# First pooling sum by an adding transfer, the shared tile in one part, and a reordered start of the expert stage

### What does this kernel compute?

```python
def _attn_ref(q, k, v):                       # [4, 8, 576, 64] each
    k_p = k.reshape(B, H, Sp, pool, D).mean(axis=3)      # pool = 8, Sp = 72
    v_p = v.reshape(B, H, Sp, pool, D).mean(axis=3)
    scores = scale * np.matmul(q, k_p.transpose(0, 1, 3, 2))
    scores = scores - np.max(scores, axis=-1, keepdims=True)
    attn = np.exp(scores)
    attn = attn / (np.sum(attn, axis=-1, keepdims=True) + 1e-09)
    return np.matmul(attn, v_p).astype(np.float32)

x = attention out, as [2304, 512]
x = _moe_ref(x, ...)     # noisy top 2 of 8 experts, 512 -> 1024 -> 512, weighted
out = _moe2_ref(x, ...)  # all of 4 experts, weighted by normalised domain_probs
```

### Which lines change?

- **Adding transfer.** `kv_raw` (three whole buffers) becomes `kv_half` (four half buffers). SP loads the first half of each K or V. For all but the first K, POOL then issues a transfer that adds the second half onto it. The first K's second half is loaded by SP into the fourth half buffer, and DVE adds it. The host lays K and V out so that a half is one contiguous run. A load now waits for the pooling four before it (load 3 for the first pooling).
- **DVE.** The second and the third sum stay on DVE, over contiguous halves.
- **Shared tile.** Scores of both halves are written side by side in the partitions of one bank pair, 64 query columns each; one maximum, one subtraction, one exponential. The values likewise, with one scaling.
- **Order of work.** ACT's high parts come after steps 3, 5, 7 and 9. All scatters of POOL stand between `low_first(1)` and `low_first(2)`. SP's four loads of expert 1 move behind the eight pad stores. ACT copies the first turned tile right after the first x load; the loads of tiles 1, 2 and 3 follow it, one before the first relu, one after it and one after the second tile's copy.

The diff, cut to its core:

```diff
             def kv_load(b, what):
                 i = 2 * b + what
-                if i >= 3:
-                    sp.wait_ge(kv_ok, i - 2)
+                if i >= 4:
+                    sp.wait_ge(kv_ok, i - 3)
+                if i == 3:
+                    sp.wait_ge(kv_ok, 1)
                 if what:
-                    sp.dma_start(kv[0:QR, i % 3, :], v[b]).then_inc(kv_in[i % 3], 16)
+                    sp.dma_start(kv[0:QR, i % 4, :], v[b][:, 0:V_HALF]).then_inc(kv_in[i % 4], 16)
                 else:
-                    sp.dma_start(kv[:, i % 3, 0:4 * SEQ], k[b]).then_inc(kv_in[i % 3], 16)
+                    sp.dma_start(kv[:, i % 4, 0:K_HALF], k[b][:, 0:K_HALF]).then_inc(kv_in[i % 4], 16)
+                if i == 0:
+                    sp.dma_start(kv[:, 3, 0:K_HALF], k[b][:, K_HALF:2 * K_HALF]).then_inc(k_rest_in, 16)
...
-            load_raw(4, 1, 0, 2)
-            load_raw(5, 1, 1, 2)
             sp.wait_ge(pad_ok, 1)
             for e in range(EXPERTS):
...
-            load_raw(6, 1, 2, 3)
-            load_raw(7, 1, 3, 3)
-            with sp.Fori(2, EXPERTS) as e:
+            with sp.Fori(1, EXPERTS) as e:
...
             def kv_add(b, what):
                 i = 2 * b + what
-                pool.wait_ge(kv_in[i % 3], 16 * (i // 3 + 1))
+                pool.wait_ge(kv_in[i % 4], 16 * (i // 4 + 1))
...
-                pool.tensor_tensor(a[:, :, 0:half], a[:, :, 0:half], a[:, :, half:2 * half], ALU.add
-                                   ).then_inc(kv_sum2, 1)
+                    pool.dma_start(kv[:, i % 4, 0:K_HALF], k[b][:, K_HALF:2 * K_HALF], accum_op=ALU.add
+                                   ).then_inc(kv_added[i % 4], 16)
...
             low_first(0)
             kv_add(2, 1)
-            scatter(0)
             kv_add(3, 0)
             kv_add(3, 1)
             low_first(1)
-            scatter(1)
+            for g in range(len(GROUPS)):
+                scatter(g)
             low_first(2)
             low_first(3)
-            scatter(2)
-            scatter(3)
-            scatter(4)
-            scatter(5)
...
+            def scores(s):
                 pair, r = divmod(s, TPP)
+                if s > 0:
+                    pe.wait_ge(sub_ok, s)
+                for lo, hi, b in parts(s):
+                    pe.wait_ge(q_in[b], 16)
+                    pe.wait_ge(kv_ok, 2 * b + 1)
+                    for m in range(HEADS // 2):
+                        mm = pe.matmul(bank[1 + m // 2][lo:hi, 144 * (m % 2):144 * (m % 2) + 144],
+                                       q_sb[:, pair, m, P * r + lo:P * r + hi],
+                                       kT[:, b % 2, m, :, :].rearrange("p a k -> p (a k)"), start=True, stop=True)
                 mm.then_inc(sc_ps, 1)
...
+                for lo, hi, b in parts(s):
+                    pe.wait_ge(v_blocks, b + 1)
+                    for c in range(CHUNKS):
+                        mm = pe.matmul(bank[5 + c // 3][lo:hi, VC * (c % 3):VC * (c % 3) + 2 * VC],
+                                       eT[:, s % 2, c, lo:hi], vbig[:, b % 2, c, :, :].rearrange("r a d -> r (a d)"),
+                                       start=(c % 3 == 0), stop=(c % 3 == 2), skip_group_check=True)
                 mm.then_inc(x_ps, 1)
...
-            scores(0, 0)
+            scores(0)
             for s in range(NT + 2):
                 if s + 1 < NT:
-                    scores(s + 1, 0)
+                    scores(s + 1)
                 if s < NT:
                     e_turn(s)
-                if s + 1 < NT and len(parts(s + 1)) > 1:
-                    scores(s + 1, 1)
...
-                if s in (4, 8, 10, 12):
+                if s in (3, 5, 7, 9):
                     high_first(next(hi))
...
             x_load(0, 0)
-            act.wait_ge(pads_out, 16 * (EXPERTS - 1))
-            act.wait_ge(rows_ok, 1)
-            for u in range(1, 4):
-                x_load(0, u)
...
             x_hi(0, 0)
+            act.wait_ge(pads_out, 16 * (EXPERTS - 1))
+            act.wait_ge(rows_ok, 1)
+            x_load(0, 1)
             relu(0, 0)
+            x_load(0, 2)
             x_hi(0, 1)
+            x_load(0, 3)
...
             def kv_pool(b, what):
...
                 if i == 0:
                     dve.wait_ge(kv_in[0], 16)
-                    then(dve.tensor_tensor(a[:, :, 0:half], a[:, :, 0:half], a[:, :, half:2 * half], ALU.add))
+                    dve.wait_ge(k_rest_in, 16)
+                    then(dve.tensor_tensor(a[:, 0:K_HALF], a[:, 0:K_HALF], kv[:, 3, 0:K_HALF], ALU.add))
                 else:
-                    dve.wait_ge(kv_sum2, i)
+                    dve.wait_ge(kv_added[i % 4], 16 * (i // 4 + 1) if i % 4 else 16 * (i // 4))
+                then(dve.tensor_tensor(a[:, 0:half], a[:, 0:half], a[:, half:2 * half], ALU.add))
```

More of the change, by code:

```diff
@@ L33 @@
 XS = 8
+K_HALF, V_HALF = 2 * SEQ, CHUNKS * POOL * HD // 2
 GROUPS = ((0, 4), (4, 8), (8, 12), (12, 15), (15, 17), (17, 18))
@@ L56, in parts, with last_use @@
     return ((0, P, 2 * pair + r // 5),)
-def part_no(s, half=0):
-    return s + (s > 4) + (s > 13) + half
+def last_use(b):
+    return max(s for s in range(NT) for _lo, _hi, batch in parts(s) if batch == b) + 1
 def build(nc, q, k, v, w_gates, noise, w1, w2, probs, w1b, w2b, out):
@@ L130, in build @@
         q_sb = sb("qT", [P, 2, HEADS // 2, PAIR], F32, a_sc)
-        kv = sb("kv_raw", [P, 3, CHUNKS * POOL * HD], F32, a_sc)
+        kv = sb("kv_half", [P, 4, CHUNKS * POOL * HD // 2], F32, a_sc)
         vp = sb("v_pooled", [QR, CHUNKS, HD], F32, a_sc)
@@ L470, in _ @@
             pe.wait_ge(c_pool, N_POOL_CONST)
-            def scores(s, half):
-                kno, b = part_no(s, half), parts(s)[half][2]
+            def scores(s):
                 pair, r = divmod(s, TPP)
[L475 to L483, removed]
+                if s > 0:
[7 more added lines that the diff above has]
+                                       kT[:, b % 2, m, :, :].rearrange("p a k -> p (a k)"), start=True, stop=True)
                 mm.then_inc(sc_ps, 1)
             def e_turn(s):
-                pe.wait_ge(exp_ok, part_no(s + 1))
+                pe.wait_ge(exp_ok, s + 1)
                 if s > 0:
@@ L493, in e_turn, with values @@
                 mm.then_inc(eT_ps, 1)
-            def values(s, half):
-                kno, b = part_no(s, half), parts(s)[half][2]
+            def values(s):
                 pe.wait_ge(eT_done, s + 1)
[L498 to L503, removed]
-                                   vbig[:, b % 2, c, :, :].rearrange("r a d -> r (a d)"),
-                                   start=(c % 3 == 0), stop=(c % 3 == 2), skip_group_check=True)
+                if s > 0:
+                    pe.wait_ge(x_ok, s)
+                for lo, hi, b in parts(s):
[4 more added lines that the diff above has]
+                                       start=(c % 3 == 0), stop=(c % 3 == 2), skip_group_check=True)
                 mm.then_inc(x_ps, 1)
             def x_turn_a(s):
-                pe.wait_ge(x_ok, part_no(s + 1))
+                pe.wait_ge(x_ok, s + 1)
                 if s > 0:
@@ L549, in _ @@
                 if 1 <= s <= NT:
-                    for half in range(len(parts(s - 1))):
-                        values(s - 1, half)
+                    values(s - 1)
                 if s >= 2:
@@ L735, in _, with exps @@
             act.wait_ge(c_pool, N_POOL_CONST)
[L737 to L741 removed]
+            def exps(s):
+                act.wait_ge(sub_ok, s + 1)
+                act.activation(ex[:, s % 2, :], ex[:, s % 2, :], ACT.Exp, scale=SCALE).then_inc(exp_ok, 1)
             def e_copy(s):
@@ L796, in _ @@
                 if s + 1 < NT:
-                    for half in range(len(parts(s + 1))):
-                        exps(s + 1, half)
+                    exps(s + 1)
                 if s in V_BLOCKS_AT:
@@ L1104, in _ @@
             kv_pool(0, 0)
-            max_subtract(0, 0)
+            max_subtract(0)
             for s in range(NT + 2):
                 if s + 1 < NT:
-                    for half in range(len(parts(s + 1))):
-                        max_subtract(s + 1, half)
+                    max_subtract(s + 1)
                 if s == 0:
@@ L1112, in _ @@
                 if 1 <= s <= NT:
-                    for half in range(len(parts(s - 1))):
-                        post(s - 1, half)
+                    post(s - 1)
                 if s in K_AT:
```

83 lines of the change are left out of this document (36 added, 47 removed).

### What does the profiler show before the change?

The page is one execution under the profiler, slowest core; times in us unless marked ns, Lnnn a source line. Parts: engine busy times, 40 slices in busy tenths (PEclk is TensorE's granted clock), DMA queues, the critical chain, the costliest instruction groups (busy, mean ns, idle before and its releaser), DMA issues.

```text
span 1523.3 us, 21891 instructions
## 1 busy us (share of the span) xinstructions
PE 1419.5 (93%) x7257; PEld 1260.3 (83%) x7258; DVE 535.4 (35%) x982; ACT 279.6 (18%) x565; POOL 475.3 (31%) x193
## 2 busy tenths in 40 slices
PE   5877399999999999983999999999999999999999
PEld 4877288888888888863999999999999999999998
DVE  5664522222222222213533334333343433334333
ACT  2443022222222222213510101101011010111100
POOL 4264363562844828006422022201221022202200
PEclk8778599999999999996999999999999999999999
DMA  9443532423423325115300000000000000000002
GB/s 324 142 174 125 166 109 81 150 96 99 155 69 124 124 70 177 49 50 168 110 28 15 14 28 28 28 0 28 28 28 0 28 28 28 0 28 0 0 21 104
DMA packets 49961, 115.00 MB, mean 75 GB/s; under 512 B 4448, under 2 KB 12768, under 8 KB 48864
## 3 DMA queue, kind: packets, MB, share of 16 engines
q1 hardware_dynamic: 32064, 73.55, 14.5%
q10 hardware_dynamic: 12096, 22.03, 4.4%
q0 software_dynamic: 5760, 18.88, 3.8%
HBM read 89.80 MB, written 28.84 MB: 78 GB/s over the span
## 4 chain that ended last, share of the span: by engine, by line
PE 53%; POOL 1%; issue 1%; DMA 0%; DVE 0%; ACT 0%; ACTq 0%; DVEq 0%; POOLq 0%
PE banks L678 26%; PE banks L695 26%; POOL y_pair L458 1%; PE banks L664 0%; DMA y_pair<-y_sorted,y_pos_int 0%; DVE x2T L1250 0%; DVE y_pair L1244 0%; DVE acc L1270 0%; ACT y_pair L916 0%; ACT x2T L910 0%; ACTq L888 0%; DVEq L1270 0%; ACTq L891 0%; DVEq L1269 0%; DVEq L1243 0%
## 5 line engine op out<-in xcount | busy, mean ns | idle before, releaser
L1270 DVE SCALAR_TENSOR_TENSOR acc<-banks,prob_norm,acc 128x512 f32<-128x512 f32 x270 | 202.0, 748 | 154.4 <-PE banks L695 154.4
L599 PE MATMUL banks<-expert_w,xT 128*128 (+1 forms) x960 | 232.1, 398 | 6.5 <-DVE xT L1193 6.5
L625 PE MATMUL banks<-expert_w,hT 128*128 (+1 forms) x960 | 224.3, 389 | 2.8 <-issue 2.8
L599 PEld LDWEIGHTS banks<-expert_w,xT 128*128 128x128 f32 x960 | 179.2, 190 | 44.1 <-issue 7.1
L625 PEld LDWEIGHTS banks<-expert_w,hT 128*128 128x128 f32 x960 | 180.2, 188 | 40.3 <-issue 3.0
L678 PE MATMUL banks<-x2T,unit_w_even 128*128 128x384 f32 x1152 | 212.4, 338 | 0.0
L678 PE MATMUL banks<-x2T,unit_w_odd 128*128 128x384 f32 x1152 | 208.6, 335 | 0.0
L1256 DVE SCALAR_TENSOR_TENSOR hD<-banks,hD 128x384 fp32r<-128x384 f32 x192 | 97.9, 552 | 313.5 <-ACT hD L930 313.5
L930 ACT ACTIVATE hD<-banks 128x384 fp32r<-128x384 f32 x192 | 83.8, 488 | 672.9 <-PE banks L678 671.1
L678 PEld LDWEIGHTS banks<-x2T,unit_w_even 128*128 128x128 f32 x1152 | 203.8, 190 | 3.3
L695 PE MATMUL banks<-unit_w_even,hD 128*128 128x512 f32 x864 | 205.9, 391 | 0.0
(11 more groups left out here) (146 smaller groups left out, 926.3 us busy)
## 6 DMA issues: line engine op xcount, KB each, us to landing
raw_weights<-in_w SPq DMA_DIRECT2D x32, 1024.0 KB, 5.2
x_rows<-x_sorted ACTq DMA_DIRECT2D x44, 256.0 KB, 2.7
y_sorted<-y_rows ACTq DMA_DIRECT2D x40, 256.0 KB, 2.0
raw_weights<-in_w1b SPq DMA_DIRECT2D x16, 512.0 KB, 3.6
raw_weights<-in_w2b SPq DMA_DIRECT2D x16, 512.0 KB, 4.5
kv_raw<-in_k SPq DMA_DIRECT2D x4, 1152.0 KB, 11.2
qT<-in_q SPq DMA_DIRECT2D x4, 1152.0 KB, 15.8
kv_raw<-in_v SPq DMA_DIRECT2D x4, 1152.0 KB, 12.0
```

The source lines that it names most:

```text
L599: mm = pe.matmul(bank[n][:, :], xT[:, u % 2, st, c, :], wall[:, bass.ds(slot, 1), 0, mv, FF * c + 512 * n:FF * c + 512 * n + 512], start=( ...
L625: mm = pe.matmul(bank[5 + u % 2][:, :], hT[:, u % 2, st, c, :], wall[:, bass.ds(slot, 1), 1, mv, D * c:D * c + D], start=(t == 0), stop=(t ...
L1270: dve.scalar_tensor_tensor(out=acc[:, tt, :], in0=bank[4 + t][:, :], scalar=probn[:, tt, bass.ds(e, 1)], in1=acc[:, tt, :], op0=ALU.mult, ...
```

### How long did it take before?

| | |
|---|---|
| median of 3 runs | 1520.35 us |
| profiled execution | 1525.04 us |
| its span | 1523.3 us |
| PE busy | 1419.5 us (93%) |
| DVE busy | 535.4 us (35%) |
| ACT busy | 279.6 us (18%) |
| POOL busy | 475.3 us (31%) |
| mean granted TensorE clock | 0.961 |

### What was predicted before the run?

Expert stages were taken as plain TensorE work, the attention stage as losing to waits and slow-clock matmuls after them. Terms -7.6 - 2.6 - 6.3 + 1.5 - 4 + 1.5 gave -17.5 us: 1503 against the 1520.35 median, range 1488 to 1514.

### Did it help?

New time over old: 0.994, so faster.

The changed kernel took 1511.65 us (median of 5 runs, 1507.74 to 1513.91) against 1520.35 before: a ratio of 0.994 (95% 0.9923 to 0.9956), 6.7 to 11.7 us faster. I had forecast 17.4 less (1503, range 1488 to 1514). The sign and the range hold. The point is some 8 us too low, and yet the profiled pair, 1525.04 and 1507.74, differs by 17.3. Both facts have to be explained together.

A forecast was written before the change was run, and what follows sets the result against it.

The forecast's parts named there:

- The shared tile: Attention tiles 4 and 13: one set instead of two saves 7.6 us on scores and 2.6 on values.
- The pooling sums: Attention stage: removing POOL's first sums saves 8.3 us of PE waits, net 6.3; adding transfers lose 1.5 at the front.
- The locks: DVE's second sums slowed beside POOL's: 14.1 us excess on DVE, of which 8.3 us reaches PE.
- none later: Adding transfers lose 1.5 us at the front and nothing afterwards, all loads being issued by step 2.
- The meeting of low part and sum at step 6: POOL's second weight piece low part meets DVE's sums for the third batch's values: 2 us taken back.
- The 1504.5: Forecast sum if DMA additions run at half the copy rate, the front losing some 1.5 us more.
- The clock: Attention stage: fewer waits mean fewer matmuls at 1.2 GHz; from nothing to 12 us, taken as 4 saved.
- should stay 1339: Time from the first up matmul to the end should stay 1339 us; any change was a sign of being wrong.
- The hand-over: Attention to first expert matmul: DVE's tile table held by POOL's low parts, x low part 0.6 late, a load 0.9: +1.5 us.
- rival 2: DVE isn't held by POOL's low parts in the hand-over; x up to 5.1 us sooner, 1497 us; chance 0.22.
- Rival 1: Slow adding transfers, one behind another, hold DVE: 1512 us at 10 us each, 1570 at 20; chance 0.10.
- Rival 3: Attention bound by its PE, DVE, ACT chain; half of 16.5 us arrives, no clock gain, 1515 us; chance 0.13.

The follow-up runs named there:

- hand-over kernel: Kernel before with only ACT's first turned-tile copy put first, low parts 2 and 3 behind all scatters, expert 1 loads behind pads: 1522.82 us, ratio 1.0012.
- the two kernels with the whole third burst: Changed kernel with low parts inside the first two scatter bursts, another between second and third: 1500.89 us; the same with K and V halves loaded first: 1502.58.

### Why was the prediction right in sign and too low?

**The shared tile** (-10.2): right in kind, 7.9 measured with 5.0 to 10.2 possible, so that the 10.2 stands at the edge. The waits of the earlier trace rows are gone. The score set is 16 matmuls in 1.74 us, where I had 2 x 1.23.

**The pooling sums** (-8.3 + 2 + 1.5, net -4.8): 3.4 measured for this part alone, with 1.2 to 5.8 possible. The locks went as told: all of L1010's sums but one take 0.75 or 0.95 us. Two sizes were off. The front lost 1.6 us in the profiled execution (first scaling at 29.16 instead of 27.53), 3.3 in its second one and 3.7 in the kernel with the adding transfers alone, not 1.5: I had the addition landing 5 to 6 us behind its issue, and from 12.93 to 22.12 it is 9.2. And "none later" was the wrong step of the prediction. I counted on the loads being issued by step 2; the adding transfer was not, since in POOL's own order it stands behind the first low part, and that waits for ACT. I had priced that queue for the scatters but not for the transfers behind it. The meeting of low part and sum at step 6 came as forecast (3.42 instead of 0.95, and 1.35 in the second execution).

The Trainium skill ("Collectives: The Full Stack", "The bandwidth ceiling: the fold count and why AG ≠ RS ≠ AR") has the DMA addition of a reduce-scatter at half the copy rate. The rows of DMA queues bear on it: the queue of POOL's transfers before, then SP's and POOL's after:

```profile
q0 software_dynamic: 5760, 18.88, 3.8%
```

```profile
q1 hardware_dynamic: 32208, 69.42, 13.4%
q0 software_dynamic: 6640, 23.01, 5.2%
```

The seven transfers add 4.13 MB and 0.052 x 16 x 1506 - 0.038 x 16 x 1523 = 327 us of engine time, 12.6 GB/s on one engine; SP's plain loads run at 69.42 MB / (0.134 x 16 x 1506) = 21.5. So the trace agrees with the rule in direction, with 0.6 of the copy rate here. (The queues' shares are rounded to 0.1%, which leaves these rates some 7% loose, and SP's loads are not all made in the crowded start.) The 1504.5 that I gave for the rule stands against the forecast of 1503: it is 1.5 nearer to the 1511.65, and still too low.

**The clock** (-4): not to be had as a term. From 0 to the first up matmul the mean granted clock was 0.77 and 0.78 in the two executions of before, 0.81 and 0.80 in the two of after, and 0.80 in the hand-over kernel, which has all waits of before. So it rose a little, no further than it does by itself. The first up matmul did come earlier by 17.2 to 19.9 us in the profiled pairs, as much as the whole sum; but the rest, 2.6 and 8.3 us longer than in before, gave a part of it back, and over the whole execution the medians fell by 8.7 and 10.2, less than the 13.5 of the other terms even without a gain of clock. This is the step that failed most, in both its halves: a gain of clock in one stage, and "should stay 1339" for the others.

**The hand-over** (+1.5): DVE was held, as forecast, and rival 2 fell. The Trainium skill ("SBUF — State Buffer", "Who interferes with whom") would have let DVE in at the change between POOL's two instructions, near 155.8; the row from 153.39 to 160.31 disagrees (the same step takes 0.19 us with the low parts between the bursts, where none runs beside it), as the one at 85.87 did. The size was off: 13.4 us from the last scatter's end to the first up matmul (151.26 to 164.62) against 15.0 before, a gain of 1.7 instead of a loss. The table needed only 3.6 us after its release (160.31 to 163.88), not 5.7. The later x loads put the second up set 0.6 later (12.1 us behind the first, 11.5 before), where I had 0.9. In the whole time this part alone shows no gain (1.0012, 0.9996 to 1.0029).

**The sum.** It gave 17.5 from waits read in one execution of before that took 4.7 us more than the median, and that was some 5 us later at tile 3 than an execution of equal code. The profiled pair repeats the 17.3 by luck. The fair comparison is of medians, 8.7 and 10.2 in the two series. By terms, with the medians of the single parts: 2.3 over-priced in the shared tile, 1.4 in the sums, 4 in the clock, and 0.9 under-priced in the hand-over (a loss of 0.6, not 1.5), 6.8 in all, which leaves the 10.7 that the three parts measured. The 4 rests on the other three adding up; the 2.3, the 1.4 and the 0.9 are each within the noise of their runs.

**The rivals.** Rival 1 in its mild form (1512, adding transfers of 10 us each) comes nearest in its number, and its size was right: POOL's transfers landed a median of 9.4 us (V) and 10.1 us (K) behind their issue, near its 10 and not near my 5 to 6. Its chain was wrong: I had the transfers one behind another, with V of batch 1 at 42, but they overlap (issued at 12.93, 14.33 and 20.97), and DVE took V of batch 1 at 34.00 without a wait. So slow transfers cost 1.6 to 3.3 us at the front and some 2 at step 6, not 9, and the agreement of 1512 with the measured time is luck. Rival 3 (half of the gain through stalls that stay, 1515) is next, and that it was this isn't shown: the stalls stay, but each part came out near its price.

### What carries over to other kernels?

Where an instruction moves to another queue, read everything that stands ahead of it there, down to what that work waits for: here a transfer was late by its place behind a low part, and a new load order alone didn't help. Don't take a clock gain as a term of a sum; take several profiled executions, compare one stage at a time, and see whether the same matmuls run at the same level in both. And break long runs of indirect transfers with other work of the same engine: that was worth 7.8 us here, nearly as much as the whole change.

### What did the hardware show that I had not expected?

- In runs of eight scatters of 1.27 us each ACT and DVE wait up to 7 us with no engine of the core named (DVE 4.24, 2.53, 3.55 and 6.81 in the changed kernel), from about 5 us into the run. DVE starts 3.4 us behind the end of the PE set that it waits for (74.29 to 77.69). In pieces of four with 4.5 us between them DVE has no such wait of 1.5 us or more (ACT has one of 3.34 and one of 3.33 in the two kernels with the whole third burst).
- Programs equal up to that point differ by 5 us at 50 us of the span by the level of the granted clock alone (score set of 8 matmuls 1.22 or 2.26 us at 37 us), and 24 matmuls behind a pause of 2.75 us took 5.71, 7.35 or 8.64.
- DVE's step on two operands of a single partition is held by POOL's as firmly as a wide one (6.92 us instead of 0.19).
